# A convolution stage and two mixtures of experts: logits by halves, a rewoven order of TensorE, two fill products, group 0 ranked in step 1, four banks for up products

## What was changed

**Convolution stage.** `logits` is now called for one half of four tiles, and `read_logits` on DVE takes each half on its own; the semaphores `logits_done` and `logits_read` count halves, and each half of `transpose` waits for the read of the same half of the group before. `fill` is 1: one product of `ones` after the first tile of each half, two in a group where there were six. `fold_turn`, `fold_hi` and `fold_lo` come in the step of their `fold`. The order in a step becomes:

| engine | order in step i |
|---|---|
| PE before | conv 0, fold_turn(i-2), conv 1, transpose half 0 and 1, conv 2, ranks(i-2), fold, logits (8 tiles), conv 3 |
| PE after | conv 0, transpose half 0, conv 1, transpose half 1, ranks(i-2), conv 2, fold, logits half 0, conv 3, logits half 1, fold_turn(i-1) |
| ACT before | read 0, fold_hi, read 1, hi_xt 0, hi_xt 1, read 2, fold_read, read 3, exps(i-1), metas |
| ACT after | read 0, hi_xt 0, exps(i-2), hi_xt 1, read 1, read 2, fold_read, read 3, metas, fold_hi |
| DVE before | fold_lo, gate_weight(i-2), lo_xt 0 and 1, dest(i-2), read and route(i-1) |
| DVE after | lo_xt 0 and 1, gate_weight(i-2), read_logits half 0, dest(i-2), read_logits half 1, route(i-1), fold_lo |

**Step 1** has an order of its own (`first_ranked` on three engines): group 0 is transposed, routed, ranked and given its places within step 1, so POOL can scatter it then; step 2 ranks nothing. PE waits for `gates_split` only ahead of group 0's logits and for `is_mod_done` only ahead of its ranks.

**Start.** SP loads `x_in` of group 1 straight after the modality numbers, ahead of the gate weights; `load_weights` (1.8 MB into `stage`) comes after the loads of group 2 and 3, and `load_turned` behind each `x_in` load instead of before it. `WARM_UP` is 6, not 10. The low parts of the down weights (`w_lo2`, four pieces) are made by DVE at the end of the stage, not by POOL at its start; ACT makes their high parts in step 3, not step 1.

**Mixtures.** The first has four banks for up products; `p_r` moves into the unused end of the transposes' second bank, so `r_ranks` waits for ACT's read of the transposes. In both mixtures PE waits for `y_read` ahead of the next unit's transposes, not behind them.

```diff
-        WARM_UP = 10
+        WARM_UP = 6
-        FILL = 6
+        FILL = 1
...
+                load(1, 0, 1)
                 sp.dma_start(bias_all[:, :, :], bias2.partition_broadcast(TP)).then_inc(s_bias, 16)
...
-                load(1, 0, 1)
                 sp.wait_ge(band_loaded, 32)
                 load_turned(sp, 0, 0)
-                load_weights(sp, 0)
                 load(2, 0, 2)
                 load(3, 0, 3)
+                load_weights(sp, 0)
...
-                def logits(i, b, k):
-
-                    for t in range(TG):
-                        half, at = divmod(t, TG // 2)
-                        if at == 0:
-                            pe.wait_ge(xt_read, i * 2 + (half + 1))
+                def logits(i, b, k, half, fill=FILL):
+
+                    pe.wait_ge(xt_read, i * 2 + (half + 1))
+                    for at in range(TG // 2):
...
-                        if t < FILL:
+                        if at < fill:
...
+                def first_ranked(i, b, k):
+
+                    conv(1, b, k, 0)
+                    transpose(0, b, 0, 0)
+                    transpose(0, b, 0, 1)
+                    conv(1, b, k, 1)
+                    conv(1, b, k, 2)
+                    pe.wait_ge(gates_split, 1)
+                    logits(0, b, 0, 0, fill=0)
+                    logits(0, b, 0, 1, fill=0)
+                    conv(1, b, k, 3)
+                    fold(pe, p_fold, *halves(1, b, k))
+                    pe.wait_ge(is_mod_done, 2)
+                    ranks(0, b, 0)
+                    fold_turn(pe, p_fold, 0)
...
+                def read_logits(i, b, k, half):
+
+                    dve.wait_ge(logits_done, i * 2 + (half + 1))
+                    part = lg[:, half * (TG // 2):(half + 1) * (TG // 2), :]
+                    link(nc.vector.tensor_copy(part, p_log[:, half, :, NLE:NLE + NL]))
+                    nc.vector.tensor_tensor(part, part, p_log[:, half, :, 0:NL], ALU.add).then_inc(logits_read, 1)
...
-            HB = 4 if last else 3
+            HB = 4
...
-            p_xt = banks[:, HB:HB + 2, :].rearrange("p b c -> p (b c)").bitcast(F32R)
+            p_xt_r = banks[:, HB:HB + 2, :].rearrange("p b c -> p (b c)")
+            p_xt = p_xt_r[:, 0:3 * UNIT].bitcast(F32R)
-            p_r = None if last else banks[:, 7, :]
+            p_r = p_xt_r[:, 3 * UNIT:1024]
...
+                    pe.wait_ge(y_read, g + 1)
                     transpose(g + 1)
-                    pe.wait_ge(y_read, g + 1)
```

More of the change, by code:

```diff
@@ L367, in halves, with folding @@
                 return h, h // 2 if isinstance(i, int) else b * 2 + (k - 1) // 2, ((k - 1) // 2) % 2, (k + 1) % 2
-            def halves_back(i, b, k):
-                h = i - 2
-                return h, h // 2 if isinstance(i, int) else b * 2 + (k - 2) // 2, k % 2
+            def folding(i, b, k):
+                h, e, _, part = halves(i, b, k)
+                return h, e, part
             def steps(eng, step):
@@ L388, in load @@
                         passed(sp)
-                    if k % 2 == 0 and not (isinstance(i, int) and i == 0):
-                        load_turned(sp, i // 2 if isinstance(i, int) else b * 2 + k // 2, (k // 2) % 2)
                     at = i * GROUP
@@ L403, in load @@
                           .then_inc(x_loaded[k % 2], 16)
+                    if k % 2 == 0 and not (isinstance(i, int) and i == 0):
+                        load_turned(sp, i // 2 if isinstance(i, int) else b * 2 + k // 2, (k // 2) % 2)
                 load(0, 0, 0)
                 sp.dma_start(mod_i[:, :], modality.rearrange("(t p) -> t p", p=TP).bitcast(I32)).then_inc(s_mod, 16)
+                load(1, 0, 1)
                 sp.dma_start(bias_all[:, :, :], bias2.partition_broadcast(TP)).then_inc(s_bias, 16)
@@ L514, in transpose @@
                         pe.wait_ge(conv_read, i * 4 + 4)
-                    if half == 0 and not (isinstance(i, int) and i == 0):
-                        pe.wait_ge(logits_read, i)
+                    if not (isinstance(i, int) and i == 0):
+                        pe.wait_ge(logits_read, i * 2 + (half - 1))
                     for t in range(TG // 2):
@@ L583, in tensor @@
                 fold(pe, p_fold, NG - 1, E - 1, 1, 1)
-                logits(NG - 1, B - 1, GB - 1)
+                logits(NG - 1, B - 1, GB - 1, 0)
+                logits(NG - 1, B - 1, GB - 1, 1)
                 fold_turn(pe, p_fold, NG - 1)
@@ L709, in vector @@
                 unlink()
-                lg_parts = [p_log[:, :, :, q * NLE:q * NLE + NL] for q in range(2)]
                 lg = logit[0:TP, :, :]
-                lg_halves = lg.rearrange("p (a t) c -> p a t c", a=2)
                 lg2 = lg[:, :, 1:NL].rearrange("p t (r j) -> p t r j", j=E)
@@ L798, in vector @@
                 fold_lo(dve, p_fold, NG - 1, E - 1, 1)
+                for q in range(N_UP, N_UP + N_DN):
+                    split_lo(dve, nc.vector, 0, q, w_lo2)
             return Stage(sync, gpsimd, tensor, scalar, vector)
```

116 lines of the change are left out of this document (73 added, 43 removed).

## The computation

```python
x = conv(x, softmax(weight))                 # 4 x 3584 tokens, 192 wide; 8 heads, 7 taps, causal
# first mixture: only tokens with x @ w_skip > 0; the others pass through
e = argmax(x @ w_gate);  gate = softmax(x @ w_gate)[e]
x = x + gate * (relu(x @ w1[e]) @ w2[e])     # 8 experts, 192 -> 1024 -> 192
# second mixture: all tokens
logits = x @ w_gate2 + modality_bias[modality_id]
out = gate2 * (relu(x @ v1[e2]) @ v2[e2])
```

## The kernel as it stood

| | us |
|---|---|
| median of 3 runs | 1265.57 |
| lowest and highest | 1264.05, 1268.19 |
| the profiled execution | 1258.39 |
| its span, first to last instruction | 1256.7 |
| convolution stage, to the first `up` of the first mixture | 308 |
| first mixture | about 340 |
| second mixture | about 600 |
| mean granted clock of TensorE, of 1.0 = 2.4 GHz | 0.935 |

### One profiled run, no edit

One profiled execution on the slowest core, in us unless ns is written; L12 is line 12 of the kernel. 1 busy time (PEld: TensorE's weight loads), 2 busy tenths in 40 slices (PEclk: granted clock), 3 DMA queues, 4 the chain that ended last, 5 costly groups with the idle time before them and its releaser, 6 DMA issues.

```text
span 1256.7 us, 27197 instructions
## 1 busy us (share of the span) xinstructions
PE 1146.6 (91%) x8505; PEld 1097.9 (87%) x8506; DVE 659.4 (52%) x1906; ACT 458.3 (36%) x867; POOL 466.5 (37%) x586
## 2 busy tenths in 40 slices
PE   5887888763999999999986999999999999999996
PEld 5776677652999999999985999999999999999996
DVE  4444444453777777777774444444444444444444
ACT  3223222221455355354532333333333333333333
POOL 5444444453432442434242432322332322332334
PEclk9778877776999999999996999999999999999998
DMA  8344443314432323432314311111111111111110
GB/s 206 91 113 118 112 114 94 85 55 149 126 112 59 117 73 94 119 109 75 98 54 143 98 42 42 39 41 43 39 42 42 39 40 44 39 42 42 39 39 26
DMA packets 85356, 97.12 MB, mean 77 GB/s; under 512 B 26706, under 2 KB 76198, under 8 KB 85330
## 3 DMA queue, kind: packets, MB, share of 16 engines
q1 hardware_dynamic: 68138, 66.26, 20.0%
q0 software_dynamic: 15072, 28.47, 7.1%
q10 hardware_dynamic: 2120, 2.09, 0.5%
HBM read 65.01 MB, written 33.54 MB: 78 GB/s over the span
## 4 chain that ended last, share of the span: by engine, by line
PE 77%; issue 8%; DVE 4%; another core or an unknown queue 3%; DMA 2%; ACT 2%; SPq 2%; DVEq 1%; ACTq 0%; POOL 0%; POOLq 0%
PE banks L979 32%; PE banks L992 22%; PE banks L988 10%; PE banks L508 2%; PE banks L536 2%; PE banks L971 1%; PE banks L534 1%; PE banks L968 1%; PE banks L969 1%; PE banks L533 1%; DMA ahead<-buckets 1%; DMA x_in<-in_x 1%; PE banks L506 1%; DVE hid_lo L1163 1%
## 5 line engine op out<-in xcount | busy, mean ns | idle before, releaser
L979 PE MATMUL banks<-xt,w_up 128*128 128x256 f32 x3600 | 454.2, 284 | 6.4 <-DVE hid_lo L1163 3.1
L979 PEld LDWEIGHTS banks<-xt,w_up 128*128 128x128 f32 x3600 | 447.7, 190 | 10.6 <-DVE hid_lo L1163 5.9
L992 PE MATMUL banks<-w_dn,hid_hi 128*128 128x384 f32 (+1 forms) x1440 | 434.7, 365 | 0.0
L1069 ACT ACTIVATE hid_hi<-banks 128x512 fp32r<-128x512 f32 x360 | 214.2, 598 | 503.3 <-PE banks L979 466.6
L988 PE MATMUL banks<-w_dn,hid_lo 128*128 128x192 f32 (+1 forms) x1440 | 356.5, 255 | 0.0
L1163 DVE SCALAR_TENSOR_TENSOR hid_lo<-banks,hid_hi 128x512 fp32r<-128x512 f32 x360 | 245.0, 690 | 194.2 <-ACT hid_hi L1069 160.7
L988 PEld LDWEIGHTS banks<-w_dn,hid_lo 128*128 128x128 f32 x1440 | 273.8, 191 | 0.0
L992 PEld LDWEIGHTS banks<-w_dn,hid_hi 128*128 128x128 f32 x1440 | 270.4, 188 | 0.0
L328 POOL DMA_INDIRECT out<-y_both,idx x114 | 112.3, 985 | 249.7 <-DVE y_both L1156 219.2
L485 POOL DMA_INDIRECT buckets<-rows,idx x128 | 121.3, 948 | 138.2 <-DVE idx L766 103.8
L921 POOL TENSOR_TENSOR split<-ahead,split 128x256 fp32r<-128x256 f32 x94 | 64.4, 685 | 289.9 <-ACT split L1054 289.9
(11 more groups left out here) (197 smaller groups left out, 1264.8 us busy)
## 6 DMA issues: line engine op xcount, KB each, us to landing
ahead<-buckets SPq DMA_DIRECT2D x94, 202.0 KB
x_in<-in_x SPq DMA_DIRECT2D x16, 672.0 KB
stage<-in_w SPq DMA_DIRECT2D x11, 768.0 KB
kept<-buckets SPq DMA_DIRECT2D x33, 202.0 KB, 2.2
stage<-in_w SPq DMA_DIRECT2D x11, 512.0 KB
stage<-in_w SPq DMA_DIRECT2D x22, 256.0 KB
w_turned<-in_w_t SPq DMA_DIRECT2D x8, 512.0 KB
w_turned<-in_w_t SPq DMA_DIRECT2D x8, 256.0 KB
```

The source lines that it names most:

```text
L979: mm = nc.tensor.matmul(o, w_up[:, slot, w, f * P:(f + 1) * P], xt[:, a * UNIT:(a + 1) * UNIT], start=(m == 0), stop=(m == len(terms) - 1))
L992: mm = nc.tensor.matmul(p_y[:, t, 0:2 * COLS], hid_hi[:, f, c], w_dn[:, slot, f, :, 0:COLS], start=(f == 0), stop=(f == FT - 1))
L1069: nc.scalar.activation(hid_hi[:, 2 * b:2 * b + 2, :], p_h[:, b % HB, :].rearrange("p (f c) -> p f c", f=2), ACT.Relu).then_inc(hi_done, 1)
```

## Timing with the edit

Change in run time: -3.3%.

| | before | after |
|---|---|---|
| median, us | 1265.87 | 1225.10 |
| lowest and highest | 1264.05, 1268.19 | 1223.26, 1226.23 |
| the profiled execution | 1258.39 | 1223.26 |
| convolution stage, to the first `up` | 308.12 | 276.88 |
| from there to the end | 948.58 | 944.72 |

The ratio is 0.967, interval 0.965 to 0.969: 40.8 us faster, where I had 22. The range held it.

What follows compares the result with a forecast made beforehand. The convolution stage was taken as bound by a ring of burst, late report, low parts and `dest`, then by PE's 15.9 us a step. Start -7.1, eleven steps -12.8, mixture -2 gave -22: 1243.5 us, range 1217 to 1275.

Steps and rivals of the forecast that it cites:

- The ring: Convolution stage: burst, late report of the transposes, low parts, `dest`, next burst set the step's 17.07 us; 14.2 after the change.
- The sum: All terms for the whole kernel: -7.1 - 12.8 + 0 - 2 = -22 us, giving 1236.4 profiled and 1243.5 median.
- PE's 12.9 us and 3 of idle: Convolution steps: PE's work plus estimated idle, 15.9 us a step, taken as the larger bound; eleven steps 12.8 us less.
- the floor: Convolution steps at 9.67 of burst, 1.83 until the report and 2.67 behind it: 14.2 us.
- The start: Up to burst 1: two early PE waits go, group 0 ranked in step 1; -7.1 us, bounds -12 and 0.
- The end of the stage: Last bursts of the convolution stage, already nearly at the new ring's length: 0 us, bounds -3 and +2.
- The mixtures: First mixture: PE's 3.1 us of waits for `hid_lo` at up products mostly go; -2 us, between -4 and 0.
- Half 1 is held: Rival, convolution steps: only transpose half 1's report waits for the burst's end; ring 17.6 us, total 1262; chance 0.17.
- The transposes are held too: Rival, convolution steps: transpose half 0 comes too late into the burst, its report held; ring 18.9 us, median 1276.6; chance 0.15.
- The clock falls: Rival, convolution steps: fewer fill products lower PE's clock, steps stay about 16.9 us, total 1254.6; chance 0.10.
- The holding goes: Rival, convolution steps: without `x_in` loads beside bursts no reports are held; steps near 12.3 us, total 1205; chance 0.08.
- the forecast case: Convolution steps: the transposes' report slips out early, logits half 0 is held; steps between 14.2 and 16.6 us, chance 0.50.

Runs made afterwards that it cites:

- the part alone: Only the mixtures' part of the change (four up banks, ranks in the transposes' second bank, moved `y_read` wait), against the kernel before: 1261.53 us, ratio 0.9955.

## Afterwards

### Why the prediction was right, and where it wasn't

**The reading of the bound was right.** The ring of burst, late report and what stands behind it was told as the bound, and its new length, 14.2 us, is what nine of eleven steps took. Two more scatters lengthened it; fill products and a clock of 0.87 didn't touch those steps. The reading of the rows was too neat in one point: in four of the first twelve bursts before the change (the second, eighth, tenth and twelfth) PE ended its last transposes only 0.2 to 2.3 us behind the burst. There it was earlier reports that came late, and PE with them.

**The sum was 19 us short.** The profiles moved by 13 us more than the forecast: the eleven steps by 14.0 more, the start by 4.9 less, the stage's end and the mixtures by 4.2 more. That the start missed the other way made the sum look better than its largest term. Another 5.7 lie between profiles and medians: the 7.2 us that I added to get from the one to the other were 1.8 after the change.

**The step that failed is the choice between the two bounds.** I took "PE's 12.9 us and 3 of idle" as the larger. The work was right (12.8). The idle term wasn't: I took it from PE's idle in the old order (40.1 us in 13 steps), which is what the old ring of 17 us left over, and added it to PE's work as if it were its own. Idle time that a ring leaves can't be a term of another bound. It was 1.8 us after, again what the ring left. At the floor the eleven steps would have been 31.6 us shorter; they were 26.8, because one step was held and in another PE's work at a clock of 0.62 took 16.0 us.

**The start: -7.1 against -2.2.** Burst 0 was put at 30.5 and came at 32.97; its effect on step 2 was seen, but taken as holding reports until about 42, and they came after 44.5. Leaving the step out brought burst 1 3.6 us forward: in the profile it costs.

**The end of the stage** gave 2.3 us where I had 0, within its bounds of 3. The four low parts on DVE take 1.94 us (271.86 to 273.80; on POOL they had taken 3.86), end 3 us ahead of the first `up`, and are hidden as I said.

**The mixtures: -2 against -3.9.** The 3.1 us for `hid_lo` went, and a wait for `pick` of 3.8 us came: the ranks' move into the transposes' bank wasn't costed. Counted from the first `up` product, the changed kernel is 2.9 us ahead at the end of the first mixture's last one, 3.3 at the second mixture's first, and 3.9 at the end. In the profile of the part alone it is 0.6 at all three, while its median brought about 6. What makes these differ is open.

**The rivals.** "Half 1 is held" to the burst's end was the case in one of eleven steps: 16.7, where I had 17.6. "The transposes are held too" came true in four steps of the run with `dest` first, one swap away in DVE's order; with its other steps that run stayed 26 us under the kernel before. The prediction put the hour at which holding begins at 3 to 6 us into a burst, and called that its weakest point. There is no such hour: reports due at 2.8 us were late, and one due at 4.4 was not (below). That half 0 was read at once in all eleven steps, at 1.3 to 4.4 us into its burst, was in part luck. "The clock falls" didn't happen over the stretch, 0.80 with two fill products, but it did in one step: 0.62, PE busy for all of 16.0 us, where I had 14.8 of work and some idle. "The holding goes" needed no absence of loads but a gap between scatters. With 0.6 us in DVE's order between the forecast case and held steps, 0.15 for that side was not too much.

### What to carry to other kernels

When a step's length doesn't change with an engine's clock or load, look for a ring through several engines and write down its members; never add idle time that one bound leaves to another bound. Try a pause in a long row of indirect DMAs when other engines' reports matter: one in each burst gave the best kernel here, 4.2% under the one before. A pause isn't free: with a second between the bursts, or one behind every scatter, POOL itself became the bound and the time went up. And compute a step's start against what it overtakes: putting `dest` 0.6 us earlier cost 15 us.

### What the runs showed of the hardware

Reports of PE to ACT and DVE can be late during an unbroken row of indirect DMAs issued from POOL. In the changed kernel those that were due 1.3 to 4.4 us into a row, half 0 of the transposes, came at once in all of the eleven bursts from 57.55 on. Those of half 1, due at 2.8 to 6.3 us, came within the row at 5.7 to 5.8 us in six of the bursts and at 7.1 to 7.2 in three, once 1.0 us behind its end, and once, due at 3.5, at once. What ACT and DVE waited for last (a convolution, logits half 0) came 1.8 to 2.2 us behind the end in ten of the eleven. So no point in the row parts late reports from others: one due at 2.8 us came at 5.8, another due at 4.4 came at once. With `dest` first one due at 2.0 us came at 4.7. Waits for late reports were at most 4.7 us in rows of four with one pause (5.3 with both), 10.0 in rows of eight; with single scatters there were none. What in the chip holds the reports the traces don't say. A form with two or three scatters always in flight wasn't tried.

The 0.94 us of a scatter on POOL isn't its landing: that came 2.42 us behind the end of the last of a row, and 7.61 beside large loads. The Trainium skill ("Perfetto Trace Analysis", DMA Instruction — SWDGE (GPSIMD)) says that the profile's end of such an instruction is the end of writing descriptors, not of moving data. POOL's waits here agree: the 2.42 us come behind that end.
